# A fused attention and two-layer kernel: the order of work inside each attention turn and across the crossing into the first layer

### What does this kernel compute?

```python
def sm_attn(qq, kk, vv):
    s = scale * np.matmul(qq, kk.transpose(0, 1, 3, 2))
    s = s - np.max(s, axis=-1, keepdims=True)
    a = np.exp(s)
    a = a / (np.sum(a, axis=-1, keepdims=True) + 1e-09)
    return np.matmul(a, vv)
# q, k, v: 8 batches x 8 heads x 576 x 64; p: 8 x 8 x 32 x 64
p_packed = sm_attn(p, k, v)
x = sm_attn(q, p_packed, p_packed)        # 4608 tokens x 512
# first layer: h = x @ w_in (512 x 2048); g = P(h) / (Q(h) + 1e-6)
y = g @ w_out                             # 2048 x 512
# second layer: h = y @ w_in2 (512 x 1024); softmax-weighted h, normalized over 1024
out = ln @ w_out2                         # 1024 x 512
```

### What was edited?

The same instructions are issued, on the same engines and buffers; their order inside each engine's list is another, and some waits move with them.

- VectorE: the small `inverse_sum1` comes first and `row_max` follows it, then `normalized_pack`, `second_sums`, `turn_keys`, `packT_low`, `turn_probs2`, `turn_probs1`, `shifted_scores`.
- TensorE: `pack` is one piece; the last pair of queries is turned behind it, then the packed values, then the first half of the job, the other query pairs, `scores_of_q`, `scores_of_packed`, and the second half of the job last.
- ScalarE: `second_terms` moves from the end of a turn to the head of the next one, and `first_terms` behind the copy of the last query pair.
- The transfers of a turn: keys, packed queries and weights first, then values, the job's store, queries.
- The crossing is laid out anew on all four engines.

```diff
@@ -337,8 +337,6 @@
         load_q(sp, 1)
 
         for i in range(GROUPS - 1):
-            if i >= 1 and job_at(i - 1) is not None:
-                store_job(sp, job_at(i - 1))
             if i + 2 < GROUPS:
                 sp.wait_ge(kT_ready, i + 1)
                 load_k(sp, i + 2)
@@ -346,16 +344,19 @@
                 load_p(sp, i + 2)
                 for n in w_loads(i):
                     load_w(sp, n)
-                sp.wait_ge(qT_done, i + 1)
-                load_q(sp, i + 2)
             else:
                 first_chunk(sp)
             wait_for(sp, pack_done, i)
             load_v(sp, i + 1)
+            if i >= 1 and job_at(i - 1) is not None:
+                store_job(sp, job_at(i - 1))
+            if i + 2 < GROUPS:
+                sp.wait_ge(qT_done, i + 1)
+                load_q(sp, i + 2)
+            else:
+                first_block(sp)
             if i == 0:
                 coefficients(sp)
-            if i + 2 == GROUPS:
-                first_block(sp)
             if i >= 2:
                 store_a2(sp, i - 2)
 
@@ -409,37 +410,41 @@
                                        start=(b == 0), stop=(b == DB - 1), skip_group_check=True)
             mm.then_inc(s1_done, 1)
 
+        def pack(pe, i):
+            if i == 0:
...
                                    start=(t == 0), stop=(t == PAIRS - 1), skip_group_check=True)
-            if half == 1:
-                mm.then_inc(pack_done, 1)
-
-        def turn_queries(pe, i):
+            mm.then_inc(pack_done, 1)
+
+        def q_pair(i, j):
+            return q_main[i % 2][:, 2 * j:2 * j + 2, :].rearrange("p t d -> p (t d)")
+
+        def turn_last_queries(pe, i):
             pe.wait_ge(q_in[i % 2], 16 * (i // 2 + 1))
             if i == 0:
                 pe.wait_ge(consts, 1)
+            wait_for(pe, qT8_out, i)
+            wait_for(pe, wp_act_out, 2 * jobs_before(i) - 1)
+            pe.transpose(turn_q8, q_pair(i, PAIRS - 1), ident[:, :]).then_inc(qT8_done, 1)
+
+        def turn_queries(pe, i):
             wait_for(pe, qT_out, i)
             wait_for(pe, wp_act_out, 2 * jobs_before(i))
-            pair = lambda j: q_main[i % 2][:, 2 * j:2 * j + 2, :].rearrange("p t d -> p (t d)")
-            pe.transpose(turn_q8, pair(PAIRS - 1), ident[:, :]).then_inc(qT8_done, 1)
             for j in range(PAIRS - 1):
-                mm = pe.transpose(turn_q[:, j // 4, j % 4 * P:(j % 4 + 1) * P], pair(j), ident[:, :])
+                mm = pe.transpose(turn_q[:, j // 4, j % 4 * P:(j % 4 + 1) * P], q_pair(i, j), ident[:, :])
             mm.then_inc(qT_done, 1)
 
         def turn_packed(pe, i):
@@ -476,37 +481,40 @@
             packed_product(pe, m, n)
 
         scores_of_packed(pe, 0)
-        for i in range(GROUPS):
+        for i in range(GROUPS - 1):
             if i >= 1:
-                pack(pe, i - 1, 0)
+                pack(pe, i - 1)
+            turn_last_queries(pe, i)
+            if i >= 1:
+                turn_packed(pe, i - 1)
+            job_block(pe, i, 0)
             turn_queries(pe, i)
             if i >= 1:
-                pack(pe, i - 1, 1)
-            job_block(pe, i, 0)
-            if i >= 1:
-                turn_packed(pe, i - 1)
+                scores_of_q(pe, i - 1)
+            scores_of_packed(pe, i + 1)
             job_block(pe, i, 1)
-            if i == GROUPS - 1:
-                pe.wait_ge(exp1_ready, GROUPS)
-                features(pe, 0)
-            if i >= 1:
-                scores_of_q(pe, i - 1)
-            if i + 1 < GROUPS:
-                scores_of_packed(pe, i + 1)
 
         last = GROUPS - 1
         b, c, d, e, f = range(JOBS - LAST_JOBS, JOBS)
+        pack(pe, last - 1)
+        turn_last_queries(pe, last)
+        turn_queries(pe, last)
+        job_block(pe, last, 0)
+        turn_packed(pe, last - 1)
+        job_block(pe, last, 1)
+        pe.wait_ge(exp1_ready, GROUPS)
+        features(pe, 0)
+        scores_of_q(pe, last - 1)
+        pe.wait_ge(wp_act_out, 2 * b - 1)
+        features(pe, 1)
         last_block(pe, b, 0)
-        pe.wait_ge(wp_act_out, 2 * (b - 1) + 1)
-        features(pe, 1)
-        pack(pe, last, 0)
-        pack(pe, last, 1)
+        pack(pe, last)
         turn_packed(pe, last)
         last_block(pe, b, 1)
+        last_block(pe, c, 0)
         scores_of_q(pe, last)
+        last_block(pe, c, 1)
         features(pe, 2)
-        last_block(pe, c, 0)
-        last_block(pe, c, 1)
         last_block(pe, d, 0)
         last_block(pe, d, 1)
         features(pe, 3)
@@ -567,59 +575,57 @@
         for i in range(GROUPS - 1):
             if i == 3:
                 next_coefficients(act)
+            if i >= 2:
+                second_terms(act, i - 2)
+            last_pair_to_sbuf(act, i)
             first_terms(act, i)
-            if len(parts_at(i)) > 1:
-                weights_high(act, parts_at(i)[0])
-            last_pair_to_sbuf(act, i)
-            qT_to_sbuf(act, i)
-            if len(parts_at(i)) == 1:
-                weights_high(act, parts_at(i)[0])
             if i == 1:
                 act.wait_ge(zeros, 1)
             if i >= 1:
                 packT_to_sbuf(act, i - 1)
+                for n in parts_at(i):
+                    weights_high(act, n)
+            qT_to_sbuf(act, i)
+            if i == 0:
+                weights_high(act, 0)
             if job_at(i) is not None:
                 job_to_sbuf(act, job_at(i), 0)
                 job_to_sbuf(act, job_at(i), 1)
-            if len(parts_at(i)) > 1:
-                weights_high(act, parts_at(i)[1])
-            if i >= 1:
-                second_terms(act, i - 1)
 
         last = GROUPS - 1
         a, b, c, d, e, f = range(job_at(last), JOBS)
+        second_terms(act, last - 2)
+        last_pair_to_sbuf(act, last)
         early["x_hi"](act, 0)
         early["block_hi"](act, 0)
+        qT_to_sbuf(act, last)
         first_terms(act, last)
-        last_pair_to_sbuf(act, last)
-        qT_to_sbuf(act, last)
         packT_to_sbuf(act, last - 1)
         job_to_sbuf(act, a, 0)
         job_to_sbuf(act, a, 1)
-        act.wait_ge(w_lo_done, GROUPS)
+        early["block_hi"](act, 1)
         early["head"](act, 0)
+        second_terms(act, last - 1)
         job_to_sbuf(act, b, 0)
-        second_terms(act, last - 1)
+        packT_to_sbuf(act, last)
+        job_to_sbuf(act, b, 1)
         act.wait_ge(probs1T_ready, GROUPS)
         early["head"](act, 1)
-        packT_to_sbuf(act, last)
-        early["block_hi"](act, 1)
-        job_to_sbuf(act, b, 1)
+        job_to_sbuf(act, c, 0)
         early["reciprocal"](act, 0)
         early["reciprocal"](act, 1)
+        job_to_sbuf(act, c, 1)
         early["head"](act, 2)
-        job_to_sbuf(act, c, 0)
-        job_to_sbuf(act, c, 1)
-        early["block_hi"](act, 2)
         job_to_sbuf(act, d, 0)
         job_to_sbuf(act, d, 1)
-        second_terms(act, last)
-        early["head"](act, 3)
+        early["block_hi"](act, 2)
         job_to_sbuf(act, e, 0)
         job_to_sbuf(act, e, 1)
+        second_terms(act, last)
+        job_to_sbuf(act, f, 0)
+        early["head"](act, 3)
+        job_to_sbuf(act, f, 1)
         early["reciprocal"](act, 2)
-        job_to_sbuf(act, f, 0)
-        job_to_sbuf(act, f, 1)
 
     def vector(dve, next_coefficients, early):
         dve.memset(packT2[:, :, :], 0.0).then_inc(zeros, 1)
@@ -704,56 +710,58 @@
         for i in range(GROUPS - 1):
             if i == 3:
                 next_coefficients(dve)
+            if i >= 1:
+                inverse_sum1(dve, i - 1)
             row_max(dve, i)
-            turn_keys(dve, i + 1)
+            if i >= 1:
+                normalized_pack(dve, i - 1)
             if i >= 2:
                 second_sums(dve, i - 2)
+            turn_keys(dve, i + 1)
             if i >= 1:
-                inverse_sum1(dve, i - 1)
-                normalized_pack(dve, i - 1)
-            turn_probs1(dve, i)
+                packT_low(dve, i - 1)
             if i >= 2:
                 turn_probs2(dve, i - 2)
-            if i >= 1:
-                packT_low(dve, i - 1)
+            turn_probs1(dve, i)
             if i >= 1:
                 shifted_scores(dve, i - 1)
 
         last = GROUPS - 1
+        inverse_sum1(dve, last - 1)
         row_max(dve, last)
+        early["x_lo"](dve, 0)
+        normalized_pack(dve, last - 1)
+        early["block_lo"](dve, 0)
         second_sums(dve, last - 2)
-        early["x_lo"](dve, 0)
-        early["block_lo"](dve, 0)
-        inverse_sum1(dve, last - 1)
-        normalized_pack(dve, last - 1)
+        packT_low(dve, last - 1)
         turn_probs1(dve, last)
-        packT_low(dve, last - 1)
         turn_probs2(dve, last - 2)
         shifted_scores(dve, last - 1)
-        early["numerator"](dve, 0)
-        second_sums(dve, last - 1)
+        early["block_lo"](dve, 1)
         inverse_sum1(dve, last)
         normalized_pack(dve, last)
+        second_sums(dve, last - 1)
```

(33 more changed lines are left out.)

### Where does the old version spend its time?

One profiled execution on the slowest core, in us unless ns is written; L12 is line 12 of the kernel. 1 busy time (PEld: TensorE's weight loads), 2 busy tenths in 40 slices (PEclk: granted clock), 3 DMA queues, 4 the chain that ended last, 5 costly groups with the idle time before them and its releaser, 6 DMA issues.

```text
span 1222.8 us, 23134 instructions
## 1 busy us (share of the span) xinstructions
PE 1160.7 (95%) x8736; PEld 1029.3 (84%) x8736; DVE 1057.4 (86%) x1686; ACT 834.9 (68%) x1334; POOL 436.3 (36%) x284
## 2 busy tenths in 40 slices
PE   5688778999999999999999999999999999999998
PEld 3344446999999999999999999987888888888887
DVE  5877879999999999999999999988687776776763
ACT  4466669888888888888888888845455454454543
POOL 2343323334243342433433333354344354343300
PEclk9878989999999999999999999999999999999999
DMA  9988856021210212202122021131121111211211
GB/s 343 334 315 295 309 189 254 31 79 47 75 62 28 81 47 72 64 28 81 48 72 64 28 82 38 55 106 30 40 62 43 51 43 43 55 48 35 60 26 35
DMA packets 72799, 116.13 MB, mean 95 GB/s; under 512 B 9728, under 2 KB 40448, under 8 KB 72704
## 3 DMA queue, kind: packets, MB, share of 16 engines
q1 hardware_dynamic: 72704, 114.85, 28.9%
HBM read 74.46 MB, written 40.37 MB: 94 GB/s over the span
## 4 chain that ended last, share of the span: by engine, by line
PE 84%; DVE 12%; issue 2%; ACT 1%; DMA 0%; SPq 0%; ACTq 0%; DVEq 0%
PE ps_y L73 11%; PE ps_y L75 11%; PE ps_y L74 11%; PE ps_h L73 6%; PE ps_h L75 6%; PE ps_h L74 6%; PE ps_o L73 5%; PE ps_o L75 5%; PE ps_o L74 5%; PE ps_h L1441 4%; PE ps_h L1442 4%; PE ps_h L1443 4%; PE ps_t L1466 2%; PE ps_s L457 2%; DVE kT L634 2%
## 5 line engine op out<-in xcount | busy, mean ns | idle before, releaser
L1065 POOL TENSOR_TENSOR den<-den,h_abs 128x576 f32<-128x576 f32 x128 | 222.0, 1734 | 403.9 <-ACT den L1018 403.9
L73 PE MATMUL ps_y<-g_hi,wout_hi 128*128 128x288 f32 x1024 | 303.2, 296 | 0.0
L74 PE MATMUL ps_y<-g_lo,wout_hi 128*128 128x288 f32 x1024 | 302.1, 295 | 0.0
L75 PE MATMUL ps_y<-g_hi,wout_lo 128*128 128x288 f32 x1024 | 301.1, 294 | 0.0
L75 PEld LDWEIGHTS ps_y<-g_hi,wout_lo 128*128 128x128 f32 x1024 | 192.9, 188 | 0.0
L74 PEld LDWEIGHTS ps_y<-g_lo,wout_hi 128*128 128x128 f32 x1024 | 192.1, 188 | 0.0
L73 PEld LDWEIGHTS ps_y<-g_hi,wout_hi 128*128 128x128 f32 x1024 | 191.8, 187 | 0.3 <-ACT wp_out L565 0.2
L73 PE MATMUL ps_h<-x_hi,wp_hi 128*128 128x288 f32 x512 | 153.2, 299 | 0.7 <-DVE num L1096 0.5
L74 PE MATMUL ps_h<-x_lo,wp_hi 128*128 128x288 f32 x512 | 151.9, 297 | 0.0
L75 PE MATMUL ps_h<-x_hi,wp_lo 128*128 128x288 f32 x512 | 151.3, 295 | 0.0
L1012 ACT ACTIVATE h_abs<-ps_h 128x576 f32<-128x576 f32 x128 | 83.3, 651 | 84.0 <-PE ps_h L75 83.8
(11 more groups left out here) (168 smaller groups left out, 2568.2 us busy)
## 6 DMA issues: line engine op xcount, KB each, us to landing
wp_scratch<-wp_out SPq DMA_DIRECT2D x32, 512.0 KB, 3.8
wp_lo<-wp_scratch SPq DMA_DIRECT2D x32, 512.0 KB, 4.1
k_main<-in_k SPq DMA_DIRECT2D x16, 576.0 KB, 6.7
q_main<-in_q SPq DMA_DIRECT2D x16, 576.0 KB, 6.3
v_main<-in_v SPq DMA_DIRECT2D x16, 576.0 KB, 7.2
y_scratch<-y_out SPq DMA_DIRECT2D x16, 576.0 KB, 3.4
y_lo<-y_scratch SPq DMA_DIRECT2D x36, 256.0 KB, 3.3
out<-result SPq DMA_DIRECT2D x144, 64.0 KB, 1.7
```

The costliest lines, as they stand in the source:

```text
L73: pe.matmul(out, lh, rh, start=first, stop=False)
L74: pe.matmul(out, lh, rl, start=False, stop=False)
L75: return pe.matmul(out, ll, rh, start=False, stop=last)
L1065: pool.tensor_tensor(den[s % 3][:, :, :], den[s % 3][:, :, :], h_abs[:, :, :], ALU.mult)\
```

### How fast was the old version?

| | |
|---|---|
| time, median of 3 runs | 1223.1 us (1221.5 to 1225.06) |
| time of the profiled execution | 1224.68 us |
| its span | 1222.8 us |
| PE, PEld busy over the span | 95%, 84% |
| DVE, ACT, POOL busy over the span | 86%, 68%, 36% |
| mean granted TensorE clock | 0.98 |
| DMA, mean over the span | 95 GB/s |

### Did it help?

Faster: a run takes 1.7% less time than it did.

The kernel took 1202.36 us (median of four runs, 1200.37 to 1204.45) against 1223.34 us before (four runs beside it, 1221.5 to 1225.06): a ratio of 0.9829, 95% interval 0.9803 to 0.9855, or 21 us less. The profiled executions have spans of 1198.6 and 1222.8 us, 24.2 us apart. So a count made in the traces explains 24.2 us, and the two executions stand some 3 us further apart than the medians.

What follows compares the result with a forecast made beforehand. VectorE was taken to bound the attention part, with 27.4 us of waits. About 1 us for each of nine earlier turns, 4 to 5 us for later ones and nothing for the crossing gave 14 us: 1209 us, range 1201 to 1220.

Steps and rivals of the forecast that it cites:

- The mechanism: Attention turns: five steps of about 4.5 us between normalizing and the scores' transpose cover TensorE's way; at full clock the wait vanishes.
- VectorE bounds the turns: Attention part, first 200 us or so: VectorE sets the pace, some 9.1 us own work, about 1 us idle per turn.
- Late turns, 4 to 5 us: Five or so late attention turns at full clock: each goes from 10.09 to about 9.2 us, 4 to 5 us saved.
- Earlier turns, about 1 us each for nine: Nine earlier attention turns, with a granted clock of 0.77 in the middle ones: about 1 us saved in each.
- The step behind it: Middle turns: at clock 0.77 TensorE's share grows by a fifth or more, needing nearly as long as VectorE.
- Transfers close to their limit at about 345 GB/s: Attention turns: a turn shorter by 9% asks for about 345 GB/s, close to what the full queue gives.
- The collision with GpSimd: Attention turns: GpSimd's product and split now run beside transposes, not the maxima's subtraction, which took 1.57 instead of 0.76 us.
- Nothing for the crossing, give or take 3 us: Crossing behind the last attention turn: no gain counted; its new order could win or lose 3 us.

### Why was the prediction right, and which terms were too small?

The forecast was a gain of 14 us and 1209 us; 21 us and 1202.36 us were measured, inside the forecast range of 1201 to 1220 us but near its end. The mechanism held. Two terms of the sum, the earlier turns and the crossing, were each too small by over 7 us in the traces, and the late turns, the start and the end gave part of that back.

**The main cause.** The kernel became 21 us faster because VectorE, which sets the pace of the attention turns, hardly waits any more; the turns bring 17 to 18 us of it and the crossing about 4. Before, it waited 21.1 us for TensorE's second scores and 6.3 us for ScalarE's high part of the packed heads; after, 2.0 and 1.4 us. Eight of the turns 1 to 14 became VectorE's own work and nothing else, 8.96 to 8.98 us, where a turn was 10.1 to 12.3. VectorE's list does not do this alone. With VectorE's order alone new the old kernel took 1225.19 us against 1224.04 for the kernel before beside it, with VectorE's and ScalarE's new 1237.44 against 1224.42, and with VectorE's alone put back the new kernel took 1241.29. In the first two the wait moved to another link of the way from the normalized values to their scores, in the third it grew to 40.4 us. So VectorE's list is needed and so is TensorE's, whose old order made the two-list kernel slower; ScalarE's was never left out of an otherwise new kernel, and that it is needed is argued, from the 21.7 us that VectorE waited for ScalarE when only its own list was new. The transfers' order is no part of it as far as these runs can tell: put back, the kernel took 1204.33 us.

**That VectorE bounds the turns, with about 9.1 us of its own work and 1 us of waits in a late turn: right.** Late turns went from 10.09 to 8.98 us. The old turns are all 9.11 us plus their waits, but for turn 1, which has less work, and turn 5 (below).

**Late turns, 4 to 5 us: the trace has 2.9.** Four of the five turns gained 1.1 us each; the other lost 1.6 us net to TensorE's unexplained stop of 2.90 us.

**Earlier turns, about 1 us each for nine: too small by 7.6 us, the term whose reason failed.** They gained 16.6 us, 1.8 each. The step behind it said that at a granted clock of 0.77 TensorE would need nearly as long as VectorE, and that the transfers were near full, so that part of the wait would stay. A small part did stay, in two of the nine turns. I had taken the slow clock as a limit on the gain, where it was more the reason for a larger one: the old order laid the wait for TensorE bare, and it was 0.81 us in the late turns, where the granted clock between the normalized values and their scores was 1.00 (the upper of its two levels, 2.4 GHz), and 1.95 us in turns 6 and 9, where it was 0.50 and 0.51 (the lower level, 1.2 GHz). Turn 6 before:

```profile
78.67 0.78 DVE L679 STREAM_TRANSPOSE probs<-ps_s 128x576 f32<-128x576 f32 x1 [1.95 <-PE ps_s L457]
```

The new order covers most of the long wait as well as all of the short one. In the new turns 5 and 6, which carry a job and in which the clock over the same way was 0.68, VectorE still waited 0.57 and 0.55 us, so there TensorE did need longer than VectorE's work; even so turn 6 went from 11.38 to 9.70 us. Turns 2 and 3, which carry no job, had clocks of 0.81 and 0.70 over the whole turn and took 8.97 and 8.96 us. And the clock itself was higher with the shorter turns: 1.00 from 75 to 100 us where it had been 0.77, so what the new order would leave of a wait at 0.50 in a turn with a job was not seen. The Trainium skill, "SBUF — State Buffer", section "SBUF: two separate sides", says that transfers and engines use disjoint ports. The trace agrees as far as it goes: at a DMA share of 1.01 VectorE's turns were at their 8.98 us.

**Transfers close to their limit at about 345 GB/s: they were not held there.** From 50 to 100 us the mean was 371 GB/s, and in the turns VectorE never waited for a transfer.

**The collision with GpSimd.** I wrote that GpSimd's work would now run beside the transposes instead of beside the subtraction. In most old turns it ran beside the transposes already; the subtraction was held in one turn, the one with two weights to split, and at one place of the crossing. The turn, before:

```profile
66.69 2.35 POOL L773 TENSOR_TENSOR win_lo<-w_raw,win_hi 128x1024 fp32r<-128x1024 f32 x1 [1.60 <-ACT win_hi L522]
...
67.49 2.16 DVE L683 TENSOR_TENSOR probs<-probs,small 128x576 f32<-128x576 f32 x1
69.57 0.74 DVE L640 TENSOR_REDUCE small<-ps_s 128x2 f32<-128x576 f32 x1
```

2.16 us in place of 0.76: in the turns exclusion cost the old kernel 1.4 us. The new order did not end it: in the same turn, turn 5, the subtraction took 1.70 us while GpSimd did its two splits (56.15 to 60.85 us), 0.9 us lost, so the turns gained 0.5 us by it. Some 17 us is what it cost the new kernel with GpSimd's split moved by a wait to where VectorE does its subtraction and small steps (1219.16 us). The order had to respect exclusion, but gained next to nothing by it.

**Nothing for the crossing, give or take 3 us: too small.** With the old crossing behind the new turns the kernel took 1206.2 us, 4 us more, though the two intervals overlap; in the traces the new crossing takes 32.6 us and the old one 40.2, behind the old turns and behind the new. The old crossing held 5.8 us of VectorE's waits and about 4.0 us in which GpSimd held a VectorE step, as here (before):

```profile
177.08 0.78 DVE L679 STREAM_TRANSPOSE probs<-ps_s 128x576 f32<-128x576 f32 x1 [3.14 <-PE ps_s L457]
...
193.04 1.98 DVE L1103 SCALAR_TENSOR_TENSOR g_hi<-num,kept,rec 128x576 fp32r<-128x576 f32 x1
...
199.84 1.25 DVE L690 TENSOR_SCALAR small<-small 128x18 f32<-128x18 f32 x1
```

L1103 is otherwise 0.81 us and L690 0.18. In the new crossing the waits come to 2.3 us (0.51, 0.17, 0.43, 0.32, 0.62 and 0.27) and the one step seen held, a product, to 0.5 us:

```profile
170.45 1.32 DVE L1123 SCALAR_TENSOR_TENSOR num<-num,kept,den 128x576 f32<-128x576 f32 x1
```

It takes 0.81 us otherwise. 5.8 + 4.0 - 2.3 - 0.5 = 7.0 us accounts for most of the 7.6; the rest was not followed. Here exclusion did cost the old kernel something; how the crossing's gain splits between waits and exclusion was read from the traces and not tried alone. Behind the crossing 1.7 us are given back, so the two layers did not stay quite as they were: TensorE waits 1.10 us there, at 188.94 us, for VectorE's low part of a weight block, and waits for nothing at that place in the kernel before.

### What carries over to other kernels?

Where one engine sets the pace of a pipelined turn and still waits, lay its own independent work over the way that its result takes through the other engines, and move the other engines' lists in the same change: here one list alone moved the wait to another link or made it longer. Count a wait at a slow TensorE clock as larger to gain, not smaller, less what the way at that clock exceeds the covering work (here 0.55 us in turn 6, against a wait of 1.95 us before). Check the placement of even the smallest VectorE steps against GpSimd's long instructions.

### What did the runs show of the hardware?

- VectorE and GpSimd excluded each other by the instruction, and a step of 32 x 2 elements paid for it as a large one does: 1.06 us for a step whose usual time is 0.16, up to the end of GpSimd's 2.93 us instruction (89.54 to 92.47). VectorE's reduce of the scores out of PSUM, at 90.66 in the middle of it, kept its 0.74 us, and so did the reciprocal of 128 x 1 elements before it, at 90.58, its 0.16. In the other direction GpSimd lost 0.57 us to a subtraction that had started 0.04 us earlier. The Trainium skill, "SBUF — State Buffer", section "SBUF: two separate sides", describes an exclusive lock on a shared pair of ports, held for the whole instruction by whichever starts first, for VectorE steps in a 2-port mode or, beside a GpSimd step that reads SBUF, with two SBUF inputs. The rows agree, in both directions.
- The granted TensorE clock was higher in the middle turns when they were shorter: 0.93 from 50 to 100 us against 0.80 before, with TensorE busy for 41.3 us there in place of 38.9.
- TensorE stopped for 2.90 us in the middle of one run of matmuls in turn 11, without a wait that the profile names. Stops of 2.07 to 2.24 us stand in the same group of matmuls, in turn 10 or 11, in three other kernels: the one with the old crossing, the one with the transfers put back and the one with GpSimd's split held. The kernel before and the three others have none there. What stopped it is open.
